# A fused attention and two-FFN kernel: the first group loaded and begun by units, and four places of the first batch's order

**Profile.** The page is one execution under the profiler, slowest core; times in us unless marked ns, Lnnn a source line. Parts: engine busy times, 40 slices in busy tenths (PEclk is TensorE's granted clock), DMA queues, the critical chain, the costliest instruction groups (busy, mean ns, idle before and its releaser), DMA issues.

```text
span 711.8 us, 22515 instructions
## 1 busy us (share of the span) xinstructions
PE 683.3 (96%) x10076; PEld 647.9 (91%) x10076; DVE 438.8 (62%) x744; ACT 248.9 (35%) x508; POOL 264.8 (37%) x243
## 2 busy tenths in 40 slices
PE   3788999999999999999999999999999999999997
PEld 2688789999999999999999899999999999999997
DVE  6886685674787764364597855365498651122875
ACT  2034434252355422213245432213145541121553
POOL 5662564463442333152363315143263211030432
PEclk9999999999999999999999999999999999999999
DMA  9431444432002010200201110200000100000010
GB/s 184 117 93 37 119 130 112 115 101 51 20 5 79 26 52 24 68 4 24 69 2 56 47 57 3 68 25 24 24 2 2 35 35 1 0 1 1 1 35 33
DMA packets 22719, 33.46 MB, mean 47 GB/s; under 512 B 3584, under 2 KB 15616, under 8 KB 22624
## 3 DMA queue, kind: packets, MB, share of 16 engines
q1 hardware_dynamic: 21472, 30.07, 15.5%
q10 hardware_dynamic: 1152, 1.97, 1.3%
HBM read 27.31 MB, written 4.72 MB: 45 GB/s over the span
## 4 chain that ended last, share of the span: by engine, by line
PE 92%; DVE 2%; POOL 2%; DMA 2%; issue 1%; ACT 1%; DVEq 0%; POOLq 0%
PE acc L768 8%; PE att L631 7%; PE acc L769 7%; PE acc L773 7%; PE hb L749 7%; PE hb L750 7%; PE hb L751 7%; PE acc L808 5%; PE hb L788 5%; PE hb L790 5%; PE hb L789 5%; PE acc L816 5%; PE acc L809 5%; PE att L677 3%; DMA k_t<-in_kT_dram 2%; PE att L653 1%
## 5 line engine op out<-in xcount | busy, mean ns | idle before, releaser
L1168 DVE SCALAR_TENSOR_TENSOR r_lo<-hb,r_hi 128x386 fp32r<-128x386 f32 (+1 forms) x96 | 53.5, 557 | 178.2 <-ACT r_hi L935 178.2
L935 ACT ACTIVATE r_hi<-hb 128x386 fp32r<-128x386 f32 (+1 forms) x96 | 47.2, 491 | 247.7 <-PE hb L751 247.7
L1263 POOL TENSOR_TENSOR k_t<-k_t,blocks 112x512 f32<-112x512 f32 x60 | 81.2, 1357 | 139.6 <-PE att L631 131.4
L1302 POOL TENSOR_TENSOR r_lo<-conv,r_hi 128x384 fp32r<-128x384 f32 x64 | 63.3, 989 | 141.5 <-ACT r_hi L950 141.5
L768 PE MATMUL acc<-r_hi,w_ch_hi 128*128 128x386 f32 (+1 forms) x288 | 103.1, 358 | 0.0
L749 PE MATMUL hb<-u_hi,w_ch_hi 128*128 128x386 f32 (+1 forms) x288 | 97.8, 340 | 0.7 <-POOL w_ch_lo L1275 0.7
L750 PE MATMUL hb<-u_hi,w_ch_lo 128*128 128x386 f32 (+1 forms) x288 | 97.4, 338 | 0.0
L769 PE MATMUL acc<-r_hi,w_ch_lo 128*128 128x386 f32 (+1 forms) x288 | 97.3, 338 | 0.0
L751 PE MATMUL hb<-u_lo,w_ch_hi 128*128 128x386 f32 (+1 forms) x288 | 96.9, 336 | 0.0
L1198 DVE SCALAR_TENSOR_TENSOR conv<-hb,convw,conv 128x384 f32<-128x384 f32 x128 | 79.1, 618 | 4.5
L631 PEld LDWEIGHTS att<-q_t,k_t 48*64 48x64 f32 (+5 forms) x3840 | 58.9, 133 | 19.1 <-issue 16.9
(11 more groups left out here) (153 smaller groups left out, 1258.5 us busy)
## 6 DMA issues: line engine op xcount, KB each, us to landing
v_p<-in_vn_dram SPq DMA_DIRECT2D x12, 384.0 KB, 3.7
out_dram<-ostage SPq DMA_DIRECT2D x23, 192.0 KB, 2.0
gates<-in_fT_dram SPq DMA_DIRECT2D x21, 192.0 KB, 3.4
q_t<-in_qT_dram SPq DMA_DIRECT2D x21, 192.0 KB, 3.6
k_t<-in_kT_dram SPq DMA_DIRECT2D x21, 192.0 KB, 3.3
ostage<-in_w_ch_dram SPq DMA_DIRECT2D x14, 192.0 KB, 3.3
conv<-in_w_ch_dram SPq DMA_DIRECT2D x10, 192.0 KB, 2.8
ostage<-in_w_out_dram SPq DMA_DIRECT2D x5, 192.0 KB, 2.4
```

**Old kernel.**

- median of 3 runs: 712.52 us (711.9 to 712.96)
- the profiled execution: 713.61 us
- its span in the trace: 711.8 us
- TensorE busy: 683.3 us, 96%
- VectorE busy: 438.8 us, 62%
- GpSimd busy: 264.8 us, 37%
- ScalarE busy: 248.9 us, 35%
- granted TensorE clock: 0.999

**Task.**

```python
# B, H, S, D = 4, 8, 768, 48; all float32
f = 1.0 / (1.0 + np.exp(-f_logit))
for t in range(S):                                  # gated linear attention
    state = f[:, :, t, :, None] * state + np.einsum('bhd,bhe->bhde', k[:, :, t], v[:, :, t])
    y[:, :, t] = np.einsum('bhd,bhde->bhe', q[:, :, t], state)
x = y.transpose(0, 2, 1, 3).reshape(B, S, H * D)    # 4 x 768 x 384
h = x.transpose(0, 2, 1) @ U @ V                    # rank 32 over the 768 tokens
u = x + h.transpose(0, 2, 1)
x = u + np.maximum(u @ w_ch1, 0.0) @ w_ch2          # 384 -> 1536 -> 384
h = np.maximum(x @ w_in, 0.0)                       # 384 -> 1024
conv_out = sum(conv_w[i] * shifted(h, i - 1) for i in range(3))   # along the tokens
out = (h * sigmoid(conv_out)) @ w_out               # 1024 -> 384
```

**Patch.** Five things. The first group's f, q and k are loaded unit by unit, with semaphores of their own for unit 0. The first 32 rows of each half of f are issued without waiting for the cleared padding. ScalarE's sigmoid, VectorE's EVEN products and TensorE's own sums and level 0 of group 0 are each done in two halves, by unit. The first group's Y is moved from 0.75 to 1.25 steps behind its place, which puts it behind the third group's T, and the first group's state updates are moved from its U to behind the third group's level 4. In the rank task VectorE copies the first strip when four of the six matmuls are done, and waits for all six only then.

```diff
--- before.py
+++ after.py
@@ -78,20 +78,26 @@
 WHOLE_SLOTS = [5, 7, 9, 19, 20, 21]
 
 
+
+STATES_AT = (DUOS - 1, LEVELS - 2)
+
+
 def schedule():
 
     order = []
 
     order += [("load", 0), ("load", 1)]
-    steps = sorted((i + 1.5 * n + 0.75 * (st == Y), n, st) for n in range(DUOS) for i, st in enumerate(STEPS))
+    steps = sorted((i + 1.5 * n + (1.25 if (n, st) == (0, Y) else 0.75 * (st == Y)), n, st)
+                   for n in range(DUOS) for i, st in enumerate(STEPS))
     for _, n, st in steps:
         if st == EVEN:
             order.append(("gates", n))
         order.append(("att", n, st))
         if (n, st) == (0, EVEN):
             order.append(("load", 2))
-        if st == U:
-            order.append(("states", n))
+
+        if st == U and n > 0 or (n, st) == STATES_AT:
+            order.append(("states", n if n < DUOS - 1 or st == U else 0))
         if n == DUOS - 1 and st == U:
             order += [("gates", DUOS), ("att", DUOS, EVEN)]
 
@@ -406,6 +412,8 @@
         quarters_taken, last_taken = sem("quarters_taken"), sem("last_taken")
         q_ready, k_ready, pairs_ready = sem("q_ready"), sem("k_ready"), sem("pairs_ready")
         k_first_ready = sem("k_first_ready")
+        unit_f, unit_q, unit_k = sem("unit_f"), sem("unit_q"), sem("unit_k")
+        gates_begun, selves_begun, k_begun = sem("gates_begun"), sem("selves_begun"), sem("k_begun")
         merged_ready = sem("merged_ready")
         turned, k_end_ready = sem("turned"), sem("k_end_ready")
         update_done, decay_done, state_ready = sem("update_done"), sem("decay_done"), sem("state_ready")
@@ -456,6 +464,24 @@
             if low_halves(n, True):
                 engine.wait_ge(w_lo_more, low_halves(n, True))
 
+        def load_first(engine, par):
+
+            for u in range(2):
+                done = [unit_f, unit_q, unit_k] if u == 0 else [loaded_f[0], loaded_q[0], loaded_k[0]]
+                parts = [slice(0, C // 2), slice(C // 2, D)] if u == 0 else [slice(0, D)]
+                for i, rows in enumerate(parts):
+                    if i == 1:
+
+                        engine.wait_ge(cleared_k, 1)
+                    engine.dma_start(gates[0][C * par:C * par + D, u * TOK:(u + 1) * TOK][rows],
+                                     fT[0, u, par, rows]).then_inc(done[0], 16)
+                if u == 0:
+                    engine.wait_ge(cleared_q, 1)
+                engine.dma_start(q_t[0][C * par:C * par + D, u * TOK:(u + 1) * TOK], qT[0, u, par]).then_inc(done[1], 16)
+                if u == 0:
+                    engine.wait_ge(cleared_k, 2)
+                engine.dma_start(k_t[0][C * par:C * par + D, u * TOK:(u + 1) * TOK], kT[0, u, par]).then_inc(done[2], 16)
+
         def slot_of(b, s):
 
             return (b * 2 * (N1 + N2) + s) % RING
@@ -532,11 +558,13 @@
                     n = task[1]
                     if n == DUOS - 1:
                         sp.wait_ge(q_ready, scaled(0, EVEN))
+                    if n == 0:
+                        load_first(sp, 0)
+                        consts()
+                        continue
                     load_f(n)
                     load_q(n)
                     load_k(n)
-                    if n == 0:
-                        consts()
                 elif kind == "piece":
                     if task[1] + AHEAD < len(PIECES):
                         piece(task[1] + AHEAD)
@@ -601,20 +629,26 @@
 
                 if st == EVEN:
                     return
-                if st == 0:
-                    if n == 0:
-                        pe.wait_ge(ones_ready, 1)
+                def own_sums(units):
+
+                    gs = slice(units[0] * PAIRS, (units[-1] + 1) * PAIRS)
+                    sums = self_products(n).rearrange("p (g h m) -> p g h m", h=2, m=32)
+                    for par, ch in QUADRANTS:
+                        rows, o = slice(C * par, C * par + D), C * ch
+                        pe.matmul(banks[o:o + C, par, :].rearrange("p (g x) -> p g x", x=C)[:, gs, 0:32], ones[rows, :],
+                                  sums[rows][:, gs, ch, :], start=True, stop=True, skip_group_check=True)
+
+                if st == 0 and n == 0:
+                    pe.wait_ge(ones_ready, 1)
+                elif st == 0:
                     pe.wait_ge(selves_ready, selves(n))
                     if set_before(n) is not None:
                         pe.wait_ge(x_copied, copies(set_before(n)))
-                    sums = self_products(n).rearrange("p (g h m) -> p g h m", h=2, m=32)
-                    for par, ch in QUADRANTS:
-                        rows, o = slice(C * par, C * par + D), C * ch
-                        pe.matmul(banks[o:o + C, par, :].rearrange("p (g x) -> p g x", x=C)[:, :, 0:32], ones[rows, :],
-                                  sums[rows][:, :, ch, :], start=True, stop=True, skip_group_check=True)
+                    own_sums(range(2))
                 if st < LEVELS:
                     c = 1 << st
-                    k_gated(pe, n, max(st - 1, 0))
+                    if (n, st) != (0, 0):
+                        k_gated(pe, n, max(st - 1, 0))
                     if st > 0:
                         pe.wait_ge(q_ready, scaled(n, st - 1))
                         if by_vector(n, st - 1):
@@ -623,6 +657,10 @@
                             pe.wait_ge(quarters_taken, quarters(n))
                     left, half = C - c if st >= 1 else C, 32 if st == 0 else 0
                     for u in range(2):
+                        if (n, st) == (0, 0):
+                            pe.wait_ge(selves_begun if u == 0 else selves_ready, 1)
+                            own_sums([u])
+                            pe.wait_ge(k_begun if u == 0 else k_first_ready, 1)
                         for r in range(PAIRS):
                             for par, ch in QUADRANTS:
                                 rows, o, first = slice(C * par, C * par + D), C * ch, at(u, r, ch)
@@ -840,6 +878,9 @@
             def load(n):
 
                 odd = slice(C, C + D)
+                if n == 0:
+                    load_first(act, 1)
+                    return
                 if n == DUOS - 1:
                     act.wait_ge(q_ready, scaled(0, EVEN))
                 act.wait_ge(cleared_k, 2 * n + 1)
@@ -854,6 +895,12 @@
 
             def sigmoid_gates(n):
                 i = set_of(n)
+                if n == 0:
+                    act.wait_ge(unit_f, 64)
+                    nc.scalar.activation(gates[0][0:PR, 0:TOK], gates[0][0:PR, 0:TOK], ACT.Sigmoid).then_inc(gates_begun, 1)
+                    act.wait_ge(loaded_f[0], 32)
+                    nc.scalar.activation(gates[0][0:PR, TOK:WIDE], gates[0][0:PR, TOK:WIDE], ACT.Sigmoid).then_inc(gates_ready, 1)
+                    return
                 act.wait_ge(loaded_f[i], 32 * set_use(n))
                 nc.scalar.activation(gates[i][0:PR, :], gates[i][0:PR, :], ACT.Sigmoid).then_inc(gates_ready, 1)
 
@@ -1065,18 +1112,39 @@
                     dve.wait_ge(decay_done, states(n, cc) - (n // DUOS + 1))
                     nc.vector.tensor_tensor(state[0:PR, new], state[0:PR, new], sums, ALU.add).then_inc(state_ready, 1)
 
+            def first_unit():
+
+                even, even_k = (split_blocks(x[0:PR, 0:TOK], 1)[:, :, 0, 0] for x in (q_t[0], k_t[0]))
+                dve.wait_ge(unit_q, 32)
+                dve.wait_ge(unit_k, 32)
+                nc.vector.tensor_tensor(self_products(0)[:, 0:TOK // 2], even, even_k, ALU.mult).then_inc(selves_begun, 1)
+                dve.wait_ge(gates_begun, 1)
+                dve.wait_ge(selves_begun, 1)
+                nc.vector.tensor_tensor(even_k, even_k, split_blocks(gates[0][0:PR, 0:TOK], 1)[:, :, 1, 0],
+                                        ALU.mult).then_inc(k_begun, 1)
+
+            def first_states(n):
+                products_made(dve, n, LEVELS)
+                if n >= 2:
+                    dve.wait_ge(y_done, outputs(n - 1 if n % DUOS == 0 else n - 2))
+                update_states(n, range(2))
+
             def attention(n, st):
                 i, j = set_of(n), n % DUOS
                 q, banks = q_t[q_of(n)][0:PR, :], duo_banks[i]
+                if (n, st) == (0, EVEN):
+                    first_unit()
                 if st == EVEN:
                     dve.wait_ge(loaded_q[q_of(n)], 32 * q_use(n))
                     dve.wait_ge(loaded_k[i], 32 * set_use(n))
                     even, even_k = split_blocks(q, 1)[:, :, 0, 0], split_blocks(k_t[i][0:PR, :], 1)[:, :, 0, 0]
-                    nc.vector.tensor_tensor(self_products(n), even, even_k, ALU.mult).then_inc(selves_ready, 1)
+                    odd_gates = split_blocks(gates[i][0:PR, :], 1)[:, :, 1, 0]
+                    sums, half = self_products(n), slice(TOK // 2 if n == 0 else 0, TOK)
+                    nc.vector.tensor_tensor(sums[:, half], even[:, half], even_k[:, half], ALU.mult).then_inc(selves_ready, 1)
```

(14 more changed lines are left out.)

**Effect.** About level: a run takes 0.26% less time than it did.

The kernel after takes 710.87 us (median of 19 runs, 709.27 to 712.16), beside 712.55 us for the kernel before (19 runs, 710.84 to 714.65). The ratio is 0.9974, with a 95% interval of 0.9965 to 0.9983: 1.85 us faster (1.2 to 2.5 us, worked out as 712.5 us times the ratio). On another chip the same kernel gave 0.9966 (0.9954 to 0.9979). The forecast was 2.7 us.

The account below looks back on a forecast made before the run. The prediction took TensorE, busy nearly without a gap from about 84 us, as the bound, so only earlier gains pay: 0.6 + 1.6 + 0.5 = 2.7 us, taking 712.5 to 709.8 us, range 708.4 to 711.4 us.

Parts of the forecast that it names:

- only the start counts: From about 84 us on TensorE is busy nearly without a gap; only gains in the first batch's attention before it pay.
- Loading: Start of first batch: 131 KB leave about 0.9 us sooner, second group's k lands 0.65 us earlier; 0.6 us carried.
- Order: First batch's attention: moving states and outputs removes TensorE's waits of 0.97 and 0.89 us, about 0.25 us returns; 1.6 us carried.
- Rank: First batch's rank sum: the first strip's copy, 0.55 us, moves under the last matmuls; 0.5 us carried.
- The way to end slower: Longer start and moved tasks bring two more TensorE issue stops of 1.70 us, giving 713.2 us; chance of slower 0.03.

**Why the prediction was right.**

The kernel after is 1.85 us faster (1.2 to 2.5 us; 2.4 us on a second chip) where 2.7 us was forecast, as a sum of 0.6 us from the loading, 1.6 us from the order of tasks and 0.5 us from the rank sum; the time, 710.87 us, lies in the range of 708.4 to 711.4 us. The main cause of the gain is the new order of the first batch's list: the two moves alone, on the kernel before, gave a ratio of 0.9976 (0.9963 to 0.9989), 1.7 us. Each part alone measured 0.9, 1.7 and 0.5 us, 3.1 us in sum and each uncertain by about 1 us, so these times don't tell whether the whole is less than its parts.

**That only the start counts**, as TensorE is full behind it, was right. From the first FFN matmul to the end every trace has 630.1 to 630.6 us.

**Loading, forecast 0.6 us.** The forecast said that the first group's earlier start would be lost in VectorE's wait for the second group's k, and that this k would come 0.6 us sooner because the first transfer leaves 0.9 us sooner. The wait grew from 1.16 to 1.61 us. Over six traces with each kind of loading the second group began at 16.71 and 16.10 us in the mean. So both effects are shown, but that the early start of the transfers made the second, and not their being split by unit, is argued: the two were never tried apart. The kernel with only the first group loaded and begun by units measured 0.9988 (0.9974 to 1.0001), so the gain at the end is likely and not proved. Putting the second group behind the first group's level 1 recovered nothing (0.9974), as VectorE had the same work to do in either order and reached the third group's first step at 25.69 us (25.61 us in the kernel after).

**Order, forecast 1.6 us.** The size was right (1.7 us with the two moves alone), the way there was only half seen. The forecast took away a wait of 0.97 us for the third group's scaled q and one of 0.89 us for its k_end copy, and treated the two moves as a sum of separate terms. They are not: the outputs' move alone measured 1.0017 (1.0003 to 1.0031), slower, and the states' move alone 0.9999 (0.9983 to 1.0015). With the states moved but the outputs in their old place, TensorE waited 0.54 us for the states and 1.50 us for the copy; only together do both waits go. In the kernel after itself, however, with the outputs put back in their old place, the ratio was 0.9973 (0.9953 to 0.9992), no clear loss, so how much the outputs' move is worth there is not settled.

Two effects that the forecast did not have went against each other in the traces. TensorE got its full clock at 57.8 us instead of 76.1 us (it was busy 7.69 of the 8 us to 58 us, 5.65 us before), and the matmuls of the three groups' outputs took 8.4 us in sum instead of 11.6 us (218 ns each for most of them, 303 ns before). It then ran out of instructions: stops of 0.70, 2.26 and 0.60 us put down to issue between 57 and 72 us, where the kernel before had none. 3.2 us won and 3.6 us paid about cancel in this pair of traces, which leaves the removed waits as the net; that they cancel was luck, as the forecast had neither. The other executions show how usual the pattern of an early rise and a fall is: the mean granted clock was 0.994 or 0.995 in 16 of the 19 executions of the kernel after and in 11 of 12 with the two moves alone, and in 2 of 35 of the kernel before run beside the latter. In the other three of the kernel after it was 1.000, so the fall did not come, and these took 709.27, 709.29 and 710.72 us, beside a median of 711.1 us for the sixteen. That points to a cost of the fall; no such execution was traced.

**Rank, forecast 0.5 us.** This is the term that was mis-sized. The forecast moved a copy of 0.55 us under the last rank matmuls. That holds at the full clock: 2.16 us from the first rank matmul to the additions with the early copy, 2.64 us with the late one. In the kernel after the clock was at its lower level there (behind the stop of 2.26 us it fell, from 68.1 to 74.9 us), the fourth matmul ran beside the last two and ended with them, and the copy came 2.80 us behind the first rank matmul as against 2.72 us before. The term was zero in both of its traces, and taking it out of 2.7 us leaves 2.2 us, inside the measured interval, which 2.7 us is not. By its time the early copy alone decides nothing: 0.9993 (0.9978 to 1.0008).

**The way to end slower** was that more stops for issue would come. They did, 5.4 us in sum instead of 2.8 us, but together with matmuls that ran faster by about as much; the forecast had counted such stops as a pure loss. The stops are waits for instructions: each of the 65 in the fourteen traces ended 2.0 to 3.1 us after a block of 16 KB had started on the instruction queue.

What stays open: whether the outputs' move is worth anything beside the other parts (0.9973 without it, 0.9974 and 0.9966 with it), what the executions without the clock's fall do, and whether fewer instructions shorten the stops: with 192 left out the kernel took 0.9959 (0.9944 to 0.9974), about 1 us less than the kernel after, and the only trace, of its slowest execution, has stops of 7.6 us in sum.

**What to carry to other kernels.**

Two moves in a list of tasks that free the same engine are not two terms of a sum: try them together before dropping either. Where one engine runs thousands of short instructions, look for idle time put down to issue in the middle of a run of like instructions; there the supply of instructions can be the limit, and a faster clock or a removed wait may come back as a stop. Laying the ends of the stops beside the starts of the instruction blocks tells. When a single trace disagrees with the medians, pool the same landmark over all traces that share the code up to it: one pair of traces showed 0.07 us the wrong way where six against six showed 0.6 us the right way. Look also at where the traced execution stands among the timed ones: two traces here are of the slowest of twelve, one of them 3.2 us above its median.

**What the hardware showed unexpectedly.**

- A block of 16 KB of instructions never followed the last in less than 3.3 us, while 256 short TensorE instructions can be run in 2.2 us at the full clock. Stops of up to 2.8 us resulted, and each of 65 ended 2.0 to 3.1 us after a block had started.
- The clock column reads 1.00 ahead of the first recorded change. In the kernel before TensorE ran at its lower level up to 76 us (matmuls of 303 ns, 218 ns once the clock was up) under a column of 1.00 and a mean of 0.999.
- When the clock rises depends on the kernel, but not on it alone. The kernel before and the one with the early rank copy alone are the same program up to the rank task, and it rose at 76.1 and at 61.7 us. In the five traces without the states' move it came up, behind 20 us, at 61.7, 64.9, 68.7, 76.1 and 78.2 us; in the nine with it at 56 to 59 us seven times, and at 66.3 and 74.7 us.
- The same loads of the first two groups let VectorE begin the second group anywhere from 16.02 to 17.25 us in six traces.
